# Loads, ranks, the tail's row table and the tail's sums reordered in an attention and mixture-of-experts kernel

### Which function is being tuned?

```python
# 1. attention over 2 x 8 heads, S = 768, D = 64; only keys of the query's own hash bucket count
mask = q_bucket[:, :, :, None] == k_bucket[:, :, None, :]      # buckets: signs of q @ proj, k @ proj (6 bits)
scores = where(mask, q @ k^T / 8, -1e9);  attn = softmax(scores) @ v
x = attn_out.transpose(0, 2, 1, 3).reshape(1536, 512)
# 2. dense mixture: 4 experts, every row through all of them (512 -> 1024 -> 512)
x = sum_e p[:, e] * (relu(x @ w1[e]) @ w2[e])
# 3. routed mixture: 8 experts, each row goes to the best two
top2 = argpartition(-(x @ w_gate + log1p(exp(x @ w_noise)) * noise), 2)[:, :2]
out[rows of e] += top2_w * (relu(x[rows of e] @ w1[e]) @ w2[e])
```

### What does the change do?

Five things are moved; no matmul and no transfer is taken away, and one small addition on GpSimd is doubled. Head 2's q and k are loaded before the copies of head 0's turned q and k. The ranks of the third batch are made before the first pass of slot 1 instead of after its second. The tail's table is loaded on GpSimd's queue ahead of its loop instead of on SyncE's behind the loop, and VectorE casts its two index columns between its two slot loops instead of after them. GpSimd makes the first weights before its wait and the second before `fetch(0)`. In the tail, VectorE's sums are ordered anew, and TensorE waits for the high parts at a block's first pass and for the low parts only at its third.

```diff
@@ heads, sync
         for j in range(2):
             load_v(j, j)
+        sp.wait_ge(qk_split, 2)
+        load_qk(2, 0)
         copy_q(0, prep_index(0, 0, 0, 1))
         copy_k(0, prep_index(0, 0, 0, 3))
-        sp.wait_ge(qk_split, 2)
-        load_qk(2, 0)
         sp.wait_ge(masks_cleared, 2)
         sp.wait_ge(misc_freed, prep_index(0, 0, 0, 5) + 1)
@@
-        def over_slots(engine, body, ahead=0):
+        def over_slots(engine, body, ahead=0, between=lambda: None):
             with engine.Fori(3, SURE - TAIL + 1 - ahead) as n:
                 body(n)
+            between()
@@ sync
             load(over_slots(sp, following) + 2)
-            sp.wait_ge(meta_written, 16 * TT)
-            sp.dma_start(tail_meta[:], rows_of[0:LIMIT, :].rearrange("(b p) n -> p b n", p=P)).then_inc(meta_loaded, 16)
@@ gpsimd, behind the scatter of meta
             pool.wait_ge(tables_ready, 1)
+            pool.wait_ge(meta_written, 16 * TT)
+            pool.dma_start(tail_meta[:], rows_of[0:LIMIT, :].rearrange("(b p) n -> p b n", p=P)).then_inc(meta_loaded, 16)
             with pool.Fori(1, (E2 - 2) // 2) as pair:
@@ gpsimd, the tail
-                pool.wait_ge(rows_written, 2 * i + 1)
+                pool.wait_ge(rows_written, i + 1)
+            weigh(0)
             pool.wait_ge(y_written, lower_done * 16)
-            weigh(0)
+            weigh(1)
             fetch(0)
             pool.wait_ge(tail_index, 2)
             pool.wait_ge(y_written, sixth_done * 16)
             pool.tensor_tensor(last_row[:], over[:], over[:], ALU.add).then_inc(rows_written, 1)
-            pool.wait_ge(rows_written, 2)
+            pool.wait_ge(rows_written, 3)
             ...
             pool.wait_ge(y_written, first_tail * 16)
-            weigh(1)
+            pool.tensor_tensor(last_row[:], over[:], over[:], ALU.add).then_inc(rows_written, 1)
+            pool.wait_ge(rows_written, 4)
             fetch(1)
@@ tensor
             pe.wait_ge(x_hi, 2)
             pe.wait_ge(sh_taken, 2)
+            rank(2)
             hidden_pass(1, 0, 0, 0)
             hidden_pass(1, 0, 1, 0)
-            rank(2)
             hidden_pass(1, 0, 2, 0)
@@ tensor, tail_row
                 if 0 in passes:
-                    pe.wait_ge(sh_lo, (first_tail + b) * 2 + 2)
+                    pe.wait_ge(sh_hi, (first_tail + b) * 2 + 2)
                     ...
                 for k in passes:
                     a, w = ((high, e2h), (high, e2l), (low, e2h))[k]
+                    if k == 2:
+                        pe.wait_ge(sh_lo, (first_tail + b) * 2 + 2)
@@ vector
-            first_tail = over_slots(dve, slot)
+            def tail_indices():
+                dve.wait_ge(meta_loaded, 16)
+                dve.tensor_copy(tail_token[:], tail_meta[:, :, 0]).then_inc(tail_index, 1)
+                dve.tensor_copy(tail_lower[:], tail_meta[:, :, 2]).then_inc(tail_index, 1)
+            first_tail = over_slots(dve, slot, between=tail_indices)
             ...
-            dve.wait_ge(meta_loaded, 16)
-            dve.tensor_copy(tail_token[:], tail_meta[:, :, 0]).then_inc(tail_index, 1)
-            dve.tensor_copy(tail_lower[:], tail_meta[:, :, 2]).then_inc(tail_index, 1)
             slot_x_low(first_tail + 2)
-            sum_rows(0)
             slot_h_low(first_tail + 1)
             tail_sum(0)
-            sum_rows(*range(1, 8))
+            sum_rows(*range(5))
             slot_h_low(first_tail + 2, own=True)
-            sum_rows(*range(8, TT))
+            sum_rows(*range(5, TT))
             tail_sum(1)
             tail_sum(2)
```

### Where does the old version spend its time?

One profiled execution on the slowest core, in us unless ns is written; L12 is line 12 of the kernel. 1 busy time (PEld: TensorE's weight loads), 2 busy tenths in 40 slices (PEclk: granted clock), 3 DMA queues, 4 the chain that ended last, 5 costly groups with the idle time before them and its releaser, 6 DMA issues.

```text
span 1202.8 us, 19673 instructions
## 1 busy us (share of the span) xinstructions
PE 1171.7 (97%) x6266; PEld 1033.8 (86%) x6267; DVE 515.2 (43%) x1188; ACT 417.9 (35%) x856; POOL 600.7 (50%) x315
## 2 busy tenths in 40 slices
PE   7999999999999999999999999999999999999995
PEld 6898889888999999999999998898788888888874
DVE  6999999996322222222222222346611111111114
ACT  4888888886111111111011111213222222223241
POOL 3345454538172222204032224033889996995973
PEclk8999999999999999999999999999999999999998
DMA  5333333221985131241111010123434444443456
GB/s 128 97 81 88 78 93 86 74 65 57 346 341 205 35 108 68 60 154 36 35 35 35 35 35 36 35 100 104 165 115 143 147 160 135 148 148 114 149 167 227
DMA packets 51245, 134.32 MB, mean 112 GB/s; under 512 B 7936, under 2 KB 14080, under 8 KB 48128
## 3 DMA queue, kind: packets, MB, share of 16 engines
q1 hardware_dynamic: 35384, 84.44, 22.1%
q0 software_dynamic: 12048, 42.50, 10.7%
q10 hardware_dynamic: 3768, 6.79, 1.5%
HBM read 74.30 MB, written 45.64 MB: 100 GB/s over the span
## 4 chain that ended last, share of the span: by engine, by line
PE 83%; DVE 4%; issue 4%; ACT 3%; POOL 2%; DMA 2%; DVEq 0%; ACTq 0%; POOLq 0%; SPq 0%
PE S L1229 22%; PE S L1248 15%; PE S L1407 11%; PE T L1450 10%; PE T L1248 7%; PE T L492 3%; PE O L514 3%; PE S L480 3%; PE S L1442 2%; DVE negmax L694 2%; ACT probs L580 1%; PE M L463 1%; DVE ptl L705 1%; PE M L501 1%; PE M L467 1%
## 5 line engine op out<-in xcount | busy, mean ns | idle before, releaser
L1562 ACT ACTIVATE m_hh<-S 128x384 fp32r<-128x384 f32 x128 | 63.0, 492 | 437.6 <-PE S L1229 437.6
L1229 PE MATMUL S<-x,m_w1h 128*128 128x384 f32 x1024 | 199.8, 336 | 0.0
L1229 PEld LDWEIGHTS S<-x,m_w1h 128*128 128x128 f32 x1024 | 179.9, 188 | 2.3
L1727 DVE SCALAR_TENSOR_TENSOR m_hl<-S,m_hh 128x384 fp32r<-128x384 f32 x128 | 71.4, 557 | 199.2 <-ACT m_hh L1562 199.2
L93 POOL TENSOR_TENSOR m_w1h<-m_w1raw,one 128x2048 fp32r<-128x2048 f32 x8 | 28.8, 3601 | 191.9 <-PE S L1229 165.8
L1229 PE MATMUL S<-x,m_w1l 128*128 128x384 f32 x512 | 109.4, 334 | 0.0
L580 ACT ACTIVATE probs<-S,ebias,escale 128x768 f32<-128x768 f32 x96 | 95.4, 994 | 8.6 <-DVE ebias L699 6.0
L384 POOL TENSOR_TENSOR acc<-olow,rnorm 64x384 f32 (+1 forms) x32 | 32.2, 1007 | 131.7 <-DVE olow L721 131.6
L705 DVE TENSOR_TENSOR ptl<-T,pth 128x384 fp32r<-128x384 f32 x192 | 97.1, 547 | 1.3 <-ACT pth L572 1.3
L694 DVE TENSOR_REDUCE negmax<-S 128x1 f32<-128x768 f32 x96 | 91.4, 952 | 11.8 <-PE S L480 11.2
L572 ACT ACTIVATE pth<-T 128x384 fp32r<-128x384 f32 x192 | 84.9, 493 | 24.0 <-PE T L492 23.3
(11 more groups left out here) (371 smaller groups left out, 2379.2 us busy)
## 6 DMA issues: line engine op xcount, KB each, us to landing
m_raw<-in_moe_w POOLq DMA_DIRECT2D x27, 1024.0 KB, 5.7
sorted_x<-zero SPq DMA_DIRECT2D x6, 4096.0 KB, 17.0
m_w1raw<-in_moe_w SPq DMA_DIRECT2D x8, 1024.0 KB, 5.2
m_w2raw<-in_moe_w SPq DMA_DIRECT2D x8, 1024.0 KB, 6.3
sl_xrow<-sorted_x SPq DMA_DIRECT2D x27, 256.0 KB, 2.7
sorted_y<-sl_y ACTq DMA_DIRECT2D x25, 256.0 KB, 2.1
k<-kN SPq DMA_DIRECT2D x32, 192.0 KB
m_raw<-in_moe_w SPq DMA_DIRECT2D x5, 1024.0 KB, 5.0
```

Source lines behind the costliest of these rows:

```text
L1229: mm = pe.matmul(psH[fc % 2][:, 0:HALF], w[u][:, c, fc * P:(fc + 1) * P], x[:, b * KC + c, cols], start=n + c == 0, stop=n == 2 and c == K ...
L1727: dve.scalar_tensor_tensor(hl[g % 2][:, fc, :], psH[fc % 2][:, 0:HALF], 0.0, f(hh[g % 2][:, fc, :]), ALU.max, ALU.subtract).then_inc(h_lo, 1)
```

### How fast was the old version?

| what | before |
|---|---|
| median of three runs | 1202.85 us |
| the profiled execution, its time / its span | 1204.41 us / 1202.8 us |
| busy: PE, DVE, ACT, POOL | 97%, 43%, 35%, 50% |
| granted TensorE clock over the span | 0.991 of full |
| granted clock at 855-861, 864-866, 866-868, 868-872 us | 1.00, 0.63, 0.52, 1.00 |
| chain that ended last, by engine | PE 83%, DVE 4%, issue 4%, ACT 3%, POOL 2%, DMA 2% |
| last block matmul pass of the loops ends | 1157.4 us |
| last fetched row tile lands / its sum is stored | 1189.2 / 1193.2 us |
| last matmul of the tail ends | 1192.4 us |

### What was expected?

The prediction took TensorE to bound nearly all of the kernel. Its terms, 1.5 + 1.75 + 1.0 + 0.85 = 5.1 us less, gave about 1197.8 us, with a range of 1194.5 to 1201.5 us.

### Did it help?

About level: a run takes 0.28% less time than it did.

The changed kernel took 1198.31 us (median of 13 runs, 1196.41 to 1201.53), beside 1201.78 us for the kernel before on the same chip (13 runs): a ratio of 0.9972, 95% interval 0.9961 to 0.9983, so some 3.4 us less. The profiled execution has a time of 1201.53 us and a span of 1199.9 us, the highest of its times; its granted clock was 0.993, that of before's was 0.991.

What follows compares the result with a forecast made beforehand.

Steps and rivals of the forecast that it cites:

- four terms at three places: First scores 1.5 us, turn of slot 2's rows 1.75 us and the clock behind it 1.0 us, tail 0.85 us.
- within 0.5%: Whole kernel: a time within 0.5% of the kernel before, given a chance of 0.57.
- one of three places: The first scores, the turn of slot 2's rows, and the tail: only shortened waits there were to pay.
- Loads at the start: First scores: the copy of the hash bits goes some 0.75 us earlier and lands sooner, 1.5 us carried through the attention.
- a quicker landing: First scores: the copy of the hash bits no longer queues behind head 2's 384 KB, part of the 1.5 us.
- Wait for slot 2's rows: Turn of slot 2's rows: third ranks start 1.8 us earlier, so 1.75 us of the 2.24 us wait go.
- Clock behind that wait: Eight matmuls behind slot 2's wait: the dip, costing about 1.7 us, may not come; 1.0 us counted.
- Tail: GpSimd's chain of fetches sets the end; early indices save only the 0.85 us before its small addition.
- TensorE's earlier last row: Tail: TensorE's last row loses a 2.8 us wait but ends before the last store lands: nothing gained.

### Why was the prediction right, and what it missed?

Forecast was a time 5.1 us lower, from four terms at three places; measured were 3.4 us, inside the range, and within 0.5%, as given the best chance. That 1197.8 us came so near to the measured 1198.31 us is partly luck: the forecast started from 1202.85 us, the median of three runs, and over 13 runs the kernel before took 1201.78 us. The direction held, and each of the four places gave something. What was missing is a fifth term, a wait that did not exist before. In the profiled executions of before and after the sum is: 1.5 us sooner at slot 1, 3.2 us by slot 4, 2.2 us lost in the next 22 slots, 0.4 us won to the end, together 2.9 us.

- **Main cause of the measured outcome.** Two moves make the kernel faster: the third batch's ranks (alone: 1200.68 us, a ratio of 0.9982), which shorten TensorE's wait for the rows of slot 2, and head 2's loads (alone: 1200.73 us, 0.9983); a slot is a block of 128 sorted rows. It is not faster by all that was forecast, because TensorE now waits for GpSimd, which splits each expert's weights into a high and a low part, and that takes 2.2 us back. With the tail's table loaded by SyncE instead of GpSimd and all else as in the change, the kernel took 1196.59 us, a ratio of 0.9950 (0.9935 to 0.9965) beside the change's 0.9972 (0.9961 to 0.9983); its 22 inner slots took 270.42 us instead of 272.64 us (270.43 us before), and TensorE's waits for GpSimd were gone.
- **The step that failed** is the premise that "a moved instruction pays only where it shortens a wait at one of three places". It asks what a move saves, not what it can cost: the load of the table was counted as free where it was put. There it holds up GpSimd by 2.9 us (1.69 us until its own scatter has landed, 0.79 us to issue, 0.45 us more), just ahead of a run of splits in which GpSimd is almost always busy. A share of 50% of the span, as the page before has it for GpSimd, is an average. From 900 to 1014 us of the kernel before, the splits follow each other with gaps of at most 1.24 us, nearly all behind a weight transfer. The second half of the miss is that TensorE came forward and used up the margin that the load needed, through the other parts of the change and through its clock. With the table and the tail alone, the start loads and the ranks being put back, the 22 slots of the trace took 272.59 us too, in an execution whose clock had not fallen. In the profiled executions: before, the low part of expert 2's last weights was ready at 938.11 us and TensorE took it up at 942.7 us, 4.6 us later; after, TensorE came 4.2 us sooner and the part was ready 1.5 us later, at 939.65 us, so it had to wait 1.04 us there.
- **Loads at the start, forecast 1.5 us:** a gain, its size not settled. With head 2's loads moved alone the kernel took 1200.73 us, a ratio of 0.9983 (0.9973 to 0.9993), 0.8 to 3.2 us less. At equal clock two traces give 1.5 us by the end of the dense mixture, but 0.5 us of it was there when the hash bits were ready. As forecast, the copy of the bits no longer stands behind the load: it goes out 0.1 us after they are ready instead of 0.8 us. The rest of the 1.75 us by which it goes out sooner (10.11 us instead of 11.86 us) is that the bits were ready 1.05 us earlier, behind turns that ran faster in this execution. What was forecast besides, a quicker landing, did not come in that trace: the copy that the scores wait for took 4.25 us, before 3.61 us. From the ready bits to the first scores it was 4.4 to 4.6 us in the three traces with the old order, and 4.4, 4.2 and 3.2 us in those with the new one.
- **Wait for slot 2's rows, forecast 1.75 us:** right. The wait was 0.57 us instead of 2.24 us, and with the third ranks moved alone 0.40 us; that kernel took 1200.68 us, a ratio of 0.9982 (0.9971 to 0.9992).
- **Clock behind that wait, forecast 1.0 us as a share of 1.7 us:** right in kind. The granted clock of 864 to 868 us was 0.57 before (a mixture of 1.2 and 2.4 GHz) and 1.00 in all three traces with a wait under 0.7 us. Where this dip comes, it costs 1.69 us. But of the three traces with the long wait of 2.2 us only two have the dip, so a share of 1.7 us was what could be had, and the timed gain of the ranks alone, 2.2 us, lies between the 1.74 us of the wait without the dip and the 3.43 us with it.
- **Tail, forecast 0.85 us:** about right. GpSimd's idle 0.85 us ahead of the tail's fetches is gone; a second weight operation ahead of its first fetches costs 0.38 us, and the stretch from slot 26's turn to the end was 50.9 us in the mean of three traces with the new tail, 51.8 us in three with the old one. As forecast, TensorE's earlier last row changes nothing at the end: it is through at 1186.8 us, and the last sum is stored at 1190.7 us. Which of the tail's edits brings what was not tried alone.

That waiting for a scatter to land is dear could be read beforehand. The Trainium skill (DMA: Bandwidth & Descriptors, section on the anatomy of one DMA on the gpsimd path) puts the fixed part of such a DMA at about 2.0 us, most of it the receipt that the data has landed. The trace agrees: in the chain of waits of the kernel after, the last scatter of table rows takes 2.10 us from issue to landing, and then the load of the table is issued:

```profile
897.75 2.10 DMA row_meta<-rt_meta,rt_meta_place
899.89 0.49 issue
...
900.42 0.12 POOL rt_tail_meta L1178
```

The rows do not show what part of the 2.10 us is the receipt.

### What carries over to other kernels?

When a small transfer is moved to a queue "ahead of" a loop, look at what the engine of that queue does next: here a load off the path held up an engine whose average was 50% but which had only 4.6 us in hand at that place, and the same load on SyncE's queue, at 1084 us, cost TensorE nothing (270.42 us for the 22 slots). Add up what the other edits of the same change do to that margin, and what the clock does to it from one execution to the next. And compare traces by the length between recurring rows (22 slots: 270.43, 272.64, 270.42 us), which shows a loss of 2 us that the spread between runs hides.

### What did the runs show of the hardware?

The granted clock differs between executions, behind places where TensorE waits. In the first 40 us it was 0.87 to 0.91 in four traces and 1.00 in two (the two that ran at 1.00 are of different kernels, one with the old order of the loads). At equal order of the loads, 0.87 against 1.00 is worth 2.3 us by slot 1 (843.60 less 841.32). The wait of 3.2 us before the first scores was followed by 0.50 from 16 to 24 us in the kernel before, and by 1.00 with the table and the tail alone. In the middle, a wait of 2.2 us was followed by about 4 us near half of full clock in two traces (0.57 at 864 to 868 us in the kernel before; 0.57, 0.50, 0.50 and 0.72 in the four microseconds from 862 us with the loads alone), and by no dip in a third. The view by windows, 0 to 40 and 840 to 880 us, the clock being the third figure from the end; first the kernel before:

```profile
0.00:40.00 40.00, 31.94 (x168) 28.32 (x170) 26.64 (x72) 22.49 (x47) 11.96 (x18) 0.87 0.48 122
840.00:880.00 40.00, 36.20 (x172) 29.39 (x172) 21.95 (x114) 10.13 (x20) 35.63 (x18) 0.96 0.45 158
```

and the same view of the kernel with table and tail alone, whose start and middle are the same program:

```profile
0.00:40.00 40.00, 30.43 (x183) 26.62 (x184) 29.02 (x78) 24.27 (x51) 14.30 (x20) 1.00 0.51 132
840.00:880.00 40.00, 36.23 (x181) 29.69 (x180) 21.22 (x107) 10.82 (x20) 34.72 (x20) 1.00 0.47 163
```

The two differ by nearly 4 us in these stretches with no instruction changed, more than the whole change brought. The Trainium skill (TensorE: Matmul & The Clock Gate, section on the clock gate) says that the clock has two levels, 1.2 and 2.4 GHz, and that the number of slow matmuls at a kernel's start varies from run to run with the same kernel. Both fit what these traces show: one-microsecond windows inside a dip read 0.50, those well outside 1.00 (0.53 to 0.76 stand only at its edges), and the first turns took 1.49 us in one execution and 0.82 us in another. In those first turns the windows show 1.00 in both, so that their slower pace was the clock is not shown. What decides in a given execution was not tried.
